# Expert units of 624 tokens in 640 slots in an attention and mixture-of-experts kernel

### Which function is being tuned?

```python
def _moe_ref(x, w_gate, w_noise, noise, w1, w2):          # x 2304 x 512, w1 8 x 512 x 1024, w2 8 x 1024 x 512
    logits = x @ w_gate
    noisy_logits = logits + np.log1p(np.exp(x @ w_noise)) * noise
    top2 = np.argpartition(-noisy_logits, 2, axis=1)[:, :2]
    ...
    for e in range(E):
        for k in range(2):
            mask = top2[:, k] == e
            h = np.maximum(x[mask] @ w1[e], 0.0)
            out[mask] += top2_w[mask, k, None] * (h @ w2[e])

def _moe2_ref(x, w1, w2, w3, w_out):
    return ((x @ w1) * (x @ w2) @ w3) @ w_out
```

### Which lines change?

A unit holds 624 tokens (CAP) and still takes 640 slots. The first products and what reads them work on halves of 312 columns. In the last of the five blocks the second products, the copy and the scatter work on 112 rows. The slot chain counts units by 624 and adds 16 to a token's slot for each full unit before it in its expert.

```diff
--- before.py
+++ after.py
@@ -36,9 +36,11 @@
 
 BLK = 5
 UNIT = BLK * P
-HALF = UNIT // 2
-UPE = -(-TOK // UNIT)
-MAXU = (2 * TOK + NE * (UNIT - 1)) // UNIT
+CAP = UNIT - 16
+HALF = CAP // 2
+LAST = CAP - (BLK - 1) * P
+UPE = -(-TOK // CAP)
+MAXU = (2 * TOK + NE * (CAP - 1)) // CAP
 NU = MAXU + 1
 SLOTS = MAXU * UNIT
 NBLK = NU * BLK
@@ -902,7 +904,7 @@
 
             chain(v.tensor_scalar(units[:], total, 0.0, None, ALU.is_gt))
             for j in range(1, UPE):
-                chain(v.scalar_tensor_tensor(out=units[:], in0=total, scalar=float(UNIT * j), in1=units[:],
+                chain(v.scalar_tensor_tensor(out=units[:], in0=total, scalar=float(CAP * j), in1=units[:],
                                              op0=ALU.is_gt, op1=ALU.add))
             chain(v.tensor_copy(ucum[0][:, 4:], units[:]))
             us, shift = 0, 1
@@ -915,6 +917,12 @@
 
             chain(v.tensor_tensor(t4[:], cum[src][:, pad:, :], tile_ps, ALU.subtract))
             chain(v.tensor_tensor(t4[:], t4[:], rank_ps, ALU.add))
+            chain(v.tensor_scalar(t5[:], t4[:], float(CAP), None, ALU.is_ge))
+            for j in range(2, UPE):
+                chain(v.scalar_tensor_tensor(out=t5[:], in0=t4[:], scalar=float(CAP * j), in1=t5[:],
+                                             op0=ALU.is_ge, op1=ALU.add))
+            chain(v.scalar_tensor_tensor(out=t4[:], in0=t5[:], scalar=float(UNIT - CAP), in1=t4[:],
+                                         op0=ALU.mult, op1=ALU.add))
             chain(v.tensor_tensor(t4[:], t4[:], ubase[:, None, :].to_broadcast([P, TT, NE]), ALU.add))
             for c in range(2):
                 chain(v.tensor_tensor(t5[:], t4[:], hot[c][:], ALU.mult))
@@ -1034,6 +1042,9 @@
 
         block = ctx.enter_context(nc.Block())
 
+        def rows_of(b):
+            return P if b < BLK - 1 else LAST
+
         def units(engine):
             return engine.value_load(keep.n_units[0:1, 0:1], min_val=1, max_val=MAXU)
 
@@ -1122,8 +1133,8 @@
                         low(u + 1, b, w1_raw, w1_hi, w1_lo, w1_hi_done, w1_lo_done, DC)
                     wait_alone(pool, y_copied, BLK * u + b + 2, keep.passed)
                     wait_alone(pool, dest_ready, u + 1, keep.passed)
-                    nc.gpsimd.indirect_dma_start(y_dram, bass.IndirectOffsetOnAxis(ap=dest[:, b:b + 1], axis=0),
-                                                 y_sb[:, b, :], None).then_inc(y_stored[b], 16)
+                    nc.gpsimd.indirect_dma_start(y_dram, bass.IndirectOffsetOnAxis(ap=dest[0:rows_of(b), b:b + 1], axis=0),
+                                                 y_sb[0:rows_of(b), b, :], None).then_inc(y_stored[b], 16)
                 for b in range(BLK):
                     wait_alone(pool, y_stored[b], 16 * u + 16, keep.passed)
                 pool.sem_inc(y_free, 1)
@@ -1187,7 +1198,7 @@
                             pe.wait_ge(w2_lo_done, FC * u + f + 1)
                             pe.wait_ge(hT_lo_done, 2 * FC * u + 2 * f + 2)
                         for r, (h, w) in enumerate(((hT_hi, w2_hi), (hT_hi, w2_lo), (hT_lo, w2_hi))):
-                            last = nc.tensor.matmul(ps[:, 4 + b % 2, :], h[:, f, b * P:(b + 1) * P], w[:, f, :],
+                            last = nc.tensor.matmul(ps[0:rows_of(b), 4 + b % 2, :], h[:, f, b * P:b * P + rows_of(b)], w[:, f, :],
                                                     start=(f == 0 and r == 0), stop=(f == FC - 1 and r == 2))
                     last.then_inc(down_done, 1)
 
@@ -1283,7 +1294,8 @@
                     act.wait_ge(down_done, BLK * u + b + 1)
                     if b == 0:
                         act.wait_ge(y_free, u + 1)
-                    nc.scalar.activation(y_sb[:, b, :], ps[:, 4 + b % 2, :], ACT.Copy).then_inc(y_copied, 1)
+                    n_rows = rows_of(b)
+                    nc.scalar.activation(y_sb[0:n_rows, b, :], ps[0:n_rows, 4 + b % 2, :], ACT.Copy).then_inc(y_copied, 1)
 
             def gated_xT_high(c, t):
                 act.wait_ge(g_xT_done, GT * c + t + 1)
```

### What did one profiled run look like?

One profiled execution on the slowest core, in us unless ns is written; L12 is line 12 of the kernel. 1 busy time (PEld: TensorE's weight loads), 2 busy tenths in 40 slices (PEclk: granted clock), 3 DMA queues, 4 the chain that ended last, 5 costly groups with the idle time before them and its releaser, 6 DMA issues.

```text
span 1211.3 us, 20521 instructions
## 1 busy us (share of the span) xinstructions
PE 1167.8 (96%) x6960; PEld 1006.9 (83%) x6960; DVE 462.6 (38%) x1002; ACT 497.4 (41%) x951; POOL 468.0 (39%) x544
## 2 busy tenths in 40 slices
PE   6999999999899799999999999999959999999998
PEld 4677677676798598989899998989859999898997
DVE  7787777777357421212121212112123131231211
ACT  4677677676550233423333333333342122221211
POOL 4766767664220354546455554545441000000000
PEclk9999999999999799999999999999979999999999
DMA  5342433421424533333324242424230201112000
GB/s 184 99 137 91 140 130 122 140 84 49 135 69 155 185 143 135 113 115 119 124 101 145 89 139 87 139 95 130 95 121 1 79 9 69 36 42 78 9 18 26
DMA packets 57235, 120.37 MB, mean 99 GB/s; under 512 B 10033, under 2 KB 18225, under 8 KB 57201
## 3 DMA queue, kind: packets, MB, share of 16 engines
q1 hardware_dynamic: 50400, 97.64, 23.6%
q0 software_dynamic: 6800, 22.29, 5.6%
HBM read 97.89 MB, written 22.02 MB: 99 GB/s over the span
## 4 chain that ended last, share of the span: by engine, by line
PE 64%; DMA 1%; DVE 1%; ACT 0%; issue 0%; SPq 0%; POOLq 0%; DVEq 0%; ACTq 0%
PE ps L1178 19%; PE ps L1190 18%; PE ps L1226 17%; PE ps L1240 8%; PE ps L1158 2%; PE ps L1201 1%; DMA k_w_raw<-y_scratch 0%; DVE e_w_lo L1356 0%; DMA y_scratch<-e_y_sb,e_dest 0%; SPq L1075 0%; DVE e_xT_lo L1350 0%; ACT e_w_hi L1254 0%; DVE k_w_raw L1377 0%; ACT k_w_raw L1299 0%; DVE e_xT_lo L1383 0%
## 5 line engine op out<-in xcount | busy, mean ns | idle before, releaser
L1109 POOL TENSOR_TENSOR e_w_lo<-k_w_raw,e_w_hi 128x512 fp32r<-128x512 f32 (+1 forms) x97 | 160.6, 1672 | 75.9 <-ACT e_w_hi L1254 75.0
L1178 PE MATMUL ps<-e_xT_hi,e_w_hi 128*128 128x320 f32 x512 | 159.0, 311 | 0.2 <-issue 0.2
L1178 PE MATMUL ps<-e_xT_hi,e_w_lo 128*128 128x320 f32 x512 | 158.8, 310 | 0.0
L1178 PE MATMUL ps<-e_xT_lo,e_w_hi 128*128 128x320 f32 x512 | 158.8, 310 | 0.0
L1365 DVE SCALAR_TENSOR_TENSOR e_hT_lo<-ps,e_hT_hi 128x320 fp32r<-128x320 f32 x128 | 63.0, 492 | 199.0 <-ACT e_hT_hi L1275 199.0
L502 DVE TENSOR_REDUCE neg_max<-ps 128x1 f32<-128x576 f32 x144 | 109.0, 757 | 63.7 <-PE ps L328 59.3
L1226 PE MATMUL ps<-e_xT_hi,e_w_hi 128*128 128x384 f32 x384 | 129.4, 337 | 1.6 <-DVE e_xT_lo L1383 1.6
L1226 PE MATMUL ps<-e_xT_lo,e_w_hi 128*128 128x384 f32 x384 | 129.2, 337 | 0.0
L1226 PE MATMUL ps<-e_xT_hi,e_w_lo 128*128 128x384 f32 x384 | 129.1, 336 | 0.0
L1190 PE MATMUL ps<-e_w_hi,e_hT_hi 128*128 128x512 f32 x320 | 128.3, 401 | 0.0
L1190 PE MATMUL ps<-e_w_hi,e_hT_lo 128*128 128x512 f32 x320 | 125.1, 391 | 0.0
(11 more groups left out here) (203 smaller groups left out, 2329.0 us busy)
## 6 DMA issues: line engine op xcount, KB each, us to landing
k_w_raw<-in_moe_w SPq DMA_DIRECT2D x18, 2048.0 KB, 8.4
a_q_raw<-in_q SPq DMA_DIRECT2D x15, 640.0 KB, 4.1
a_k_raw<-in_k SPq DMA_DIRECT2D x15, 576.0 KB, 5.0
k_w_raw<-y_scratch SPq DMA_DIRECT2D x10, 768.0 KB, 5.4
v_sb<-in_v SPq DMA_DIRECT2D x16, 352.0 KB, 2.9
k_raw<-x_scratch SPq DMA_DIRECT2D x18, 256.0 KB, 2.7
out<-e_x_rows SPq DMA_DIRECT2D x18, 256.0 KB, 2.0
x_scratch<-e_x_rows SPq DMA_DIRECT2D x16, 256.0 KB, 2.3
```

The lines of the kernel that those rows point to most:

```text
L1109: nc.gpsimd.tensor_tensor(lo[:, c, :], raw[:, c, :], as_f32(hi[:, c, :]), ALU.subtract).then_inc(lo_sem, 1)
L1178: last = nc.tensor.matmul(ps[:, 2 * (f % 2) + half, 0:HALF], w[:, c, f * P:(f + 1) * P], x[:, c, cols], start=(c == 0 and r == 0), stop=(c ...
```

### How fast was the old version?

| | |
|---|---|
| median of 3 runs | 1214.0 us (1212.91 to 1215.87) |
| the profiled execution | 1213.03 us, span 1211.3 us |
| granted TensorE clock, mean | 0.986 |
| TensorE matmuls | busy 1167.8 us, 96% of the span, 6960 instructions |
| TensorE weight loads | busy 1006.9 us, 83% |
| VectorE, ScalarE, GpSimd | busy 38%, 41%, 39% |
| chain that ended last, first products (L1178) | 19% of the span |
| chain that ended last, second products (L1190) | 18% |
| chain that ended last, gated stage (L1226, L1240) | 17% and 8% |

### What was expected?

TensorE was taken to set the time in the eight expert units; -5.1 (first products) - 0.3 (last store) + 1.4 (slot chain) = -4.0 us, so 1214.0 becomes 1210.0 us, range 1207.5 to 1213.0.

### Faster or slower?

The kernel needs nearly the same time, 0.3% less.

The kernel takes 1210.43 us (median of 7, 1209.92 to 1211.12), before 1214.0 us (median of 7, 1212.91 to 1215.87; the table of before gives the same median and range as of 3): 3.6 us less. The ratio is 0.997 with a 95% interval of 0.9961 to 0.9979, which is 2.5 to 4.7 us. The profiled execution took 1210.36 us with a span of 1208.6 us, against 1213.03 and 1211.3 us.

The account below looks back on a forecast made before the run.

Parts of the forecast that it names:

- First products: Eight expert units: 1536 first products, each eight columns narrower, save 3.3 ns each, 5.1 us in all.
- the rule: First products in the expert units: each column costs 0.417 ns, expected to hold at 312 columns.
- a half that begins at column 312: First products' unaligned second half: named as a smaller risk, with no size given.
- Second products: Expert units: no gain in time, as the moving operand stays 512 columns wide and only the stationary one narrows to 112.
- Slot chain: Routing, ahead of the inverse products: four new vector instructions 0.34 us apart put the whole 1.36 us on the path.
- Last scatter: Last store ahead of the gated stage, 2.93 us: an eighth fewer rows may give 0.3 us.
- A ninth unit: Expert units: one expert over 624 tokens adds a unit, at least 56 us, time about 1267 us; chance 7%.

### Why was the prediction right?

It forecast 1210.0 us, 4.0 us less, from a gain in the expert units and a loss in routing; measured were 1210.43 us, 3.6 us less. Over 0.3% less was given the highest chance, 0.54; the measured time lies a hair inside 0.3%, which was given 0.36. The main cause of the gain is the eight columns fewer in each of the 1536 first products: a full expert unit took 57.71 us before and 57.09 us after, 5.0 us in eight units. TensorE works there without a gap, so every column that leaves its stream leaves the end as well. With 312 columns and 112 rows but without the four new vector instructions of routing the kernel took 1209.42 us, 4.6 us below before, with units of the same 57.09 us. With the four vector instructions alone the units stayed at 57.71 us, and the kernel was 1.8 us slower than before (0.1 to 2.4 us).

Step by step:

- First products: estimated at 5.1 us, from 80 ns between matmuls of 320 and 512 columns. The starts show 3.5 ns less each and 0.67 us less in the 192 of a full unit, 5.3 us in all. A second step, from 312 to 308 columns, gave another 0.42 us in 192. That is 0.44 and 0.55 ns a column, where 0.417 was forecast: fewer columns paid at both widths, slightly more than by the rule, and a half that begins at column 312 cost nothing that shows. The page "TensorE: Matmul & The Clock Gate" of the Trainium skill gives N / 2.4 + 2.5 ns from start to start at full clock for back-to-back matmuls of N columns ("Wait — 56ns, not 53.3ns?"), from which 135.8 ns at 320 columns and 3.3 ns for 8 columns are estimates. The traces agree nearly on the slope (3.5 ns) and differ on the fixed part: 146.7 ns at 320 columns, in a stream where every matmul has a weight load of its own; the measurement decides.
- Second products: expected to gain nothing, as their stream stays 512 wide. Right that there was no gain, but there was a small loss that the sum put at nothing; with 112 rows in the last block as the only change a unit took 0.04 us more, 0.3 us in all.
- Slot chain, the serial vector instructions that give each token its slot: forecast as 1.36 us, wholly on the path, since TensorE was already waiting for VectorE. Measured: 1.30 us between the four new starts and the same 1.30 us more until the first inverse product, with a listed wait for VectorE of 1.37 us. Before, the first inverse product started 0.45 us after the product ahead of it, where 0.23 us is the pace: the wait of 0.2 us was there.
- Last scatter: this term had the wrong sign. It was to give 0.3 us, as an eighth of its rows is gone; it took 3.11 us after and 3.12 us with the last block changed alone, against 2.93 us before and 2.94 us with the four vector instructions alone: 0.18 us longer. The step that failed was to scale a transfer of 2.9 us by its rows. The scatters of 128, 112 and 104 rows (2.93, 3.11 and 3.31 us) were carried in 80 packets each, and show no share that falls with the rows. This and the loss in the second products are why the gain is smaller than forecast, 0.5 and 0.3 us of it; the first products gave 0.2 us more than forecast and hid a part.
- A ninth unit was named as the strongest way to a slower kernel, at 7% and about 1267 us. It stayed away by four tokens, as the fullest expert of this input holds 620; the prediction did not know that and gave a chance. With units of 616 tokens a ninth ran, and the kernel took 1264.75 us.

The shares of the change by the traces are -5.0 (units, the 0.3 us of the last block in it) + 1.3 (chain) + 0.2 (scatter) = -3.5 us, against 3.6 us measured. The two profiled spans differ by 2.7 us only: 0.5 us went the other way in attention, where the code is the same, and 0.9 us in the first unit, where the clock was back at 2.4 GHz after 17 slow first products in place of 9. Of the remainder, the way from the inverse products to the first expert product was 0.15 us longer, and what follows the last scatter, the same code again, 0.75 us shorter. That the sum of the parts meets the measured 3.6 us to 0.1 us is in part luck: the interval of the measured gain is 2.5 to 4.7 us.

### What carries over to other kernels?

When TensorE streams without a gap, padding columns cost their full share: count columns times matmuls, and take the price of one column from starts of two widths. Before small instructions are added to a serial chain, it pays to look whether its reader already waits; here a wait of 0.2 us meant that four instructions of 0.33 us each went straight to the end. A transfer isn't to be scaled by its rows without traces of two sizes; here an eighth fewer rows made it 0.2 us longer. A capacity cut that fits the data gains tenths of a per cent, and one that misses by a few tokens costs a whole unit, here 57 us for four tokens: state the bound beside the gain.

### What did the runs show of the hardware?

- A scatter of fewer rows was longer. The last scatter of a kernel took 2.93 and 2.94 us with 128 rows, 3.11, 3.11 and 3.12 us with 112, and 3.31 us with 104. The last block of every other unit agrees: 2.70 to 2.73 us with 128 rows (two traces), 2.92 to 2.99 us with 112 (three) and 3.10 to 3.22 us with 104 (one). Each had 80 packets, whatever its rows: the queue's total stayed at 6800 packets while its bytes fell from 22.29 to 22.03 MB. The packets aren't fewer; why they took longer was not tried.
- The moments at which the clock falls and comes back around nearly the same pause of TensorE (6.0 to 6.4 us) wander: it fell to 1.2 GHz 3.0 to 5.2 us after the last product ahead of the pause, and 9 to 18 first products then ran at the slow pace, in six traces, by and large more of them the later it fell. The first products of the first unit took 1.3 to 2.3 us longer than those of a full unit by it; the 1.0 us between these is over a quarter of the effect of the change. Two single profiles of before and after can't be compared at that precision without taking it out.
- The granted clock shows in the times too. Of 14 executions of the kernel before, the eight with a mean granted clock of 0.986 took 1213.0 to 1214.1 us and the six with 0.984 took 1214.8 to 1215.8 us. The change at 0.986 took 1209.9 to 1210.9 us (four executions), so its gain stands at equal clock.
- Stretches with the same code differ between executions: the rank products started between 368.65 and 370.52 us, and from the last unit's end to the first gated product it took 15.60 to 16.57 us in the five traces with eight units.
